# A third staging place for late operand steps, an earlier first split for the next super, and the w_in sums on VectorE in place of GpSimd

### What is the reference?

```python
scores = scale * q_c @ k_c.transpose(...)          # chunks of 64, head_dim 64
x = softmax(scores) @ v_c                          # reshaped to 2304 x 512
h = x @ w_in;  x = (h - tanh(h)) @ w_out           # first MLP
h = x @ w_in2; out = (h * tanh(softplus(h))) @ w_out2   # second MLP
```

### What was edited?

Late steps (the last seven) go over three staging places instead of two and then one; the third lies in the second part of g_hi and g_lo. Unit 2 waits for all stores from that place. The sums of w_in's operands move from GpSimd to VectorE. The first part of the next super's first pair is split during the last pair of this super, and its other two parts after unit 3 instead of unit 7.

```diff
-STEP_PLACE = [0 if k >= EARLY_STEPS + 4 else k % 2 for k in range(len(STEPS))]
+STEP_PLACE = [k % 2 for k in range(EARLY_STEPS)] + [0, 2, 1, 0, 2, 0, 2]
@@
+        o_hi.append(g_hi[:, :, :].rearrange("p a n -> p (a n)")[:, WIDE:2 * WIDE])
+        o_lo.append(g_lo[:, :, :].rearrange("p a n -> p (a n)")[:, WIDE:2 * WIDE])
@@ GpSimd
-            def add_in(n):
-                pool.wait_ge(in_lo_done, 3 * n + 1)
-                add_blocks(raw_in(n), in_sums, 4 * n)
...
-                    if 2 <= j + 1 < PAIRS:
-                        add_in(PAIRS * s + j + 1)
...
-                if s + 1 < SUPERS:
-                    add_in(PAIRS * (s + 1))
-                    add_in(PAIRS * (s + 1) + 1)
@@ ScalarE, in_hi
                     elif s > 0 and j < 2:
-                        act.wait_ge(product_ready, 7 * PAIRS * s)
+                        act.wait_ge(product_ready, 7 * (PAIRS * s - 1 + j))
@@ ScalarE, unit_hi
+                if u == 2:
+                    act.wait_ge(step_stored[2], stored_before(len(STEPS), 2))
@@ ScalarE, the supers
+                    if j == PAIRS - 1 and s + 1 < SUPERS:
+                        in_hi(n + 1, 0)
...
                     if more and at == 3:
-                        in_hi(after, 0)
+                        in_hi(after, 1)
+                        in_hi(after, 2)
...
-                    if more and at == 7:
-                        in_hi(after, 1)
-                        in_hi(after, 2)
@@ VectorE
+            def add_in(n):
+                a22, a11, a12, a21 = (raw_in(n)[:, i * BLOCK:(i + 1) * BLOCK] for i in range(4))
+                dve.wait_ge(in_lo_done, 3 * n + 1)
+                dve.tensor_tensor(a22, a21, a22, ALU.add).then_inc(in_sums, 1)
+                dve.wait_ge(in_sums, 4 * n + 1)
+                dve.tensor_tensor(a21, a11, a21, ALU.subtract).then_inc(in_sums, 1)
+                dve.wait_ge(in_sums, 4 * n + 2)
+                dve.tensor_tensor(a11, a22, a11, ALU.subtract).then_inc(in_sums, 1)
+                dve.wait_ge(in_sums, 4 * n + 3)
+                dve.tensor_tensor(a12, a12, a11, ALU.subtract).then_inc(in_sums, 1)
@@ VectorE, the supers
                     take_sum(n, M2)
+                    if 2 <= j + 1 < PAIRS:
+                        add_in(n + 1)
...
                     keep_c21(n)
+                    if j == PAIRS - 1 and s + 1 < SUPERS:
+                        in_lo(n + 1, 0)
+                        add_in(n + 1)
                     if s == 0 and j > 0:
                         step_lo(EARLY_STEPS + j - 1)
...
                     if more and at == 3:
-                        in_lo(after, 0)
+                        in_lo(after, 1)
+                        in_lo(after, 2)
...
                     if more and at == 19:
                         in_lo(after + 1, 0)
+                        add_in(after + 1)
```

More of the change, by code:

```diff
@@ L330, in build @@
         y_kept, y_moved = sem("y_kept"), sem("y_moved")
-        raw_loaded, step_stored = [[sem(f"{n}{r}") for r in range(2)] for n in ("raw_loaded", "step_stored")]
+        raw_loaded, step_stored = [[sem(f"{n}{r}") for r in range(3)] for n in ("raw_loaded", "step_stored")]
         weight_sums, token_sums = sem("weight_sums"), sem("token_sums")
@@ L451, in _ @@
                     store_step(STEP_AT[GROUPS - 1, f])
-                if f in PREP_AT and PREP_AT[f][1] == 0:
-                    add_in(PREP_AT[f][0])
             pool.wait_ge(step_lo_done, EARLY_STEPS)
@@ L506, in load_tokens @@
             def load_tokens(s, i):
-                for place in range(2):
+                for place in range(3 if s == SUPERS - 1 else 2):
                     sp.wait_ge(step_stored[place], stored_before(LAST_TOKEN_STEP[s] + 1, place))
@@ L699, in step_hi @@
                 place = STEP_PLACE[k]
-                if k > 1:
+                if stored_before(k, place) > 0:
                     act.wait_ge(step_stored[place], stored_before(k, place))
@@ L977, in mlp1_group @@
                         in_lo(*PREP_AT[f])
+                        if PREP_AT[f][1] == 0:
+                            add_in(PREP_AT[f][0])
                 split_g_lo(FT * g + FT - 1)
@@ L1086, in _ @@
                     if more and at == 3:
-                        in_lo(after, 0)
+                        in_lo(after, 1)
+                        in_lo(after, 2)
                     if at // QUADS == 1:
                         t2(s, at % QUADS)
-                    if more and at == 7:
-                        in_lo(after, 1)
-                        in_lo(after, 2)
                     if at // QUADS == 2:
```

### What does the profiler show before the change?

The page is one execution under the profiler, slowest core; times in us unless marked ns, Lnnn a source line. Parts: engine busy times, 40 slices in busy tenths (PEclk is TensorE's granted clock), DMA queues, the critical chain, the costliest instruction groups (busy, mean ns, idle before and its releaser), DMA issues.

```text
span 804.5 us, 13075 instructions
## 1 busy us (share of the span) xinstructions
PE 785.7 (98%) x5132; PEld 727.6 (90%) x5132; DVE 494.8 (62%) x709; ACT 365.2 (45%) x583; POOL 216.5 (27%) x275
## 2 busy tenths in 40 slices
PE   8999999999999999999999996999999999999998
PEld 7999999988888888888889885999999999999998
DVE  6866655564446554435542775787466886576874
ACT  4544443433334333334333664645365644466543
POOL 2430344403330323305320563302143202232000
PEclk9999999999999999999999999999999999999999
DMA  7653266434343353403546435698425697423683
GB/s 262 211 170 124 89 203 204 150 115 136 128 157 114 105 171 114 148 1 119 187 166 192 174 133 207 232 403 322 144 78 184 216 409 284 150 75 110 205 268 129
DMA packets 50956, 140.58 MB, mean 175 GB/s; under 512 B 7504, under 2 KB 15440, under 8 KB 50896
## 3 DMA queue, kind: packets, MB, share of 16 engines
q1 hardware_dynamic: 39648, 96.75, 34.7%
q0 software_dynamic: 11104, 42.74, 15.3%
q10 hardware_dynamic: 144, 0.26, 0.1%
HBM read 99.88 MB, written 35.91 MB: 169 GB/s over the span
## 4 chain that ended last, share of the span: by engine, by line
PE 86%; DVE 6%; DMA 2%; POOL 2%; ACT 1%; issue 1%; SPq 1%; DVEq 0%; ACTq 0%
PE psum L1221 8%; PE psum L1222 8%; PE psum L1223 8%; PE psum L1208 8%; PE psum L1209 7%; PE psum L1210 7%; PE psum L1353 6%; PE psum L1355 6%; PE psum L1354 6%; PE psum L1317 6%; PE psum L1319 6%; PE psum L1318 6%; PE psum L1165 1%; DMA t_lo<-o 1%; PE psum L1131 1%
## 5 line engine op out<-in xcount | busy, mean ns | idle before, releaser
L921 DVE TENSOR_TENSOR pool_words<-psum,pool_words 128x512 f32<-128x512 f32 (+1 forms) x80 | 50.6, 632 | 111.4 <-ACT pool_words L667 111.4
L1221 PE MATMUL psum<-g_hi,w_hi 128*128 128x512 f32 (+1 forms) x320 | 117.6, 367 | 0.1
L1223 PE MATMUL psum<-g_hi,w_lo 128*128 128x512 f32 (+1 forms) x320 | 117.5, 367 | 0.0
L1222 PE MATMUL psum<-g_lo,w_hi 128*128 128x512 f32 (+1 forms) x320 | 117.5, 367 | 0.0
L1208 PE MATMUL psum<-x_hi,w_hi 128*128 128x512 f32 (+1 forms) x300 | 111.9, 373 | 0.0
L1210 PE MATMUL psum<-x_hi,w_lo 128*128 128x512 f32 (+1 forms) x300 | 110.3, 368 | 0.0
L1209 PE MATMUL psum<-x_lo,w_hi 128*128 128x512 f32 (+1 forms) x300 | 110.2, 367 | 0.0
L1317 PE MATMUL psum<-w_hi 128*128 128x384 f32 x288 | 98.4, 342 | 10.7 <-ACT pool_words L777 8.6
L667 ACT ACTIVATE pool_words<-psum 128x512 f32<-128x512 f32 (+1 forms) x80 | 44.3, 553 | 134.4 <-PE psum L1210 124.4
L1319 PE MATMUL psum<-w_hi,w_lo 128*128 128x384 f32 x288 | 97.5, 339 | 0.0
L1318 PE MATMUL psum<-w_lo,w_hi 128*128 128x384 f32 x288 | 97.5, 339 | 0.0
(11 more groups left out here) (144 smaller groups left out, 1585.5 us busy)
## 6 DMA issues: line engine op xcount, KB each, us to landing
w_hi<-s_hi SPq DMA_DIRECT2D x42, 512.0 KB, 5.7
w_lo<-s_lo SPq DMA_DIRECT2D x42, 512.0 KB, 7.2
w_hi<-t_hi SPq DMA_DIRECT2D x18, 384.0 KB, 6.4
w_lo<-t_lo SPq DMA_DIRECT2D x18, 384.0 KB, 7.7
w_hi_words<-w SPq DMA_DIRECT2D x11, 512.0 KB, 3.4
w_lo_words<-w SPq DMA_DIRECT2D x11, 512.0 KB, 3.5
pool_words<-qT SPq DMA_DIRECT2D x18, 256.0 KB, 4.1
pool_words<-v SPq DMA_DIRECT2D x18, 256.0 KB, 4.8
```

Of the source, the lines that this page charges most:

```text
L1221: pe.matmul(ps, w_hi[:, 1, cols], g_hi[:, s, here], start=f == 0, stop=False)
L1222: pe.matmul(ps, w_hi[:, 1, cols], g_lo[:, s, here], start=False, stop=False)
L1223: mm = pe.matmul(ps, w_lo[:, 1, cols], g_hi[:, s, here], start=False, stop=f == FT - 1)
```

### What were the times without the change?

| | before |
|---|---|
| median of 3 runs | 806.36 us (805.9 to 807.44) |
| the profiled execution: time, span | 806.29 us, 804.5 us |
| TensorE busy | 785.7 us (98%) |
| VectorE busy | 494.8 us (62%) |
| ScalarE busy | 365.2 us (45%) |
| GpSimd busy | 216.5 us (27%) |
| DMA, mean | 175 GB/s, 140.58 MB |

### Faster or slower?

New time over old: 1.0049, so close to no change.

| | before | after |
|---|---|---|
| median | 805.9 us (805.27 to 807.44, 7 runs) | 809.65 us (808.8 to 811.71, 7 runs) |
| ratio to before | | 1.0049, 95% interval 1.0036 to 1.0063 |
| span of the profiled execution | 804.5 us | 809.1 us |

The account below looks back on a forecast made before the run. TensorE was taken to be held by what feeds it in super 0: 16.5 us lost before, 2.5 + 7 + 2.5 = 12 after, so 4.5 gained. Forecast 802.0 us, range 798.5 to 806.5.

Parts of the forecast that it names:

- 16.5 us lost in super 0's products before: TensorE from 445 to 508 us, held by what feeds it: 10.7 us idle, the rest at a lower granted clock.
- 2.5 us still lost there, with VectorE nearly full: Super 0's pairs after the change: VectorE's four added operations per pair, 0.4 us each, nearly fill it; together 2.5 us lost.
- A new stall of about 7 us at unit 2: Unit 2 waits for the last step's store until T + 11.3 us; units 0 and 1 occupy TensorE until T + 4.2.
- The landing of the store: Last step's store before unit 2: 4.6 us from issue to landing, a median.
- The end of the last step: VectorE after super 0's products: copy 0.5 us, next super's first split 0.9, sums 1.6, last step 0.95.
- slower case: VectorE loses 1.5 us a pair in super 0, last store lands in 9 us beside loads: about 809 us; slower 0.14.
- 2.5 us for the clock after it: TensorE after unit 2's stall: lower clock costs perhaps 2.5 us more, as after the old stall.
- The earlier split worth at most half a microsecond for each super: Splitting earlier for the next supers gains at most half a microsecond each, the size of the waits there.
- The sum: 16.5 us lost before, 2.5 + 7 + 2.5 = 12 after, so 4.5 us gained.

### Why was the prediction wrong?

A super is 768 of the second MLP's tokens: 8 pairs of products with w_in, then 28 units with w_out. A token step makes one operand of the last super and stages it in SBUF, from where GpSimd stores it. The stage lengths below are those of the profiled executions.

**The main cause.** The changed kernel is 0.49% slower (1.0036 to 1.0063) because its last token step is staged in a place that is also unit 2's operand place: ScalarE may not write unit 2's operand before that step's store has landed, so that TensorE idles 12.24 us behind unit 1 of super 0. With the order of the places altered for four steps, so that the last step lies elsewhere, and nothing else changed, the kernel took 800.21 us, 0.9917 of the time before (0.9904 to 0.993). The three places without the move of the sums and the earlier split already brought a stall of 6.3 us; the earlier split ahead of the last step and the loads ahead of its store made it 12.24. The stall and the slow clock behind it (12.3 + 2.4 us) outweigh what the three places and the sums win in the products of super 0 (63.8 us in place of 74.7).

**16.5 us lost in super 0's products before: right.** They took 74.7 us. Undisturbed, the products of super 1 took 58.4 us, 16.3 less.

**2.5 us still lost there, with VectorE nearly full: too small by 3.1 us.** The products took 63.8 us, 5.6 over the 58.2 of super 1 in the changed kernel. The forecast priced VectorE's four sums by their own time, 0.4 us each, and that was right (0.42). It left out that GpSimd still does sums for the tokens of super 2, three of them in the same moment as the first of VectorE's four. VectorE's then takes 2.28 us (the others 2.27 and 2.31) in place of 0.42, next to GpSimd's 1.85:

```profile
450.91 1.85 POOL L410 TENSOR_TENSOR pool_words<-pool_words 128x768 f32<-128x768 f32 x1
...
450.78 2.28 DVE L857 TENSOR_TENSOR w_lo_words<-w_lo_words 128x256 f32<-128x256 f32 x1
```

It ends at 453.06, right behind GpSimd's at 452.76, and GpSimd's 1.85 us is the median of its line in this trace: VectorE's was held, the time was not shared. The Trainium skill, "SBUF — State Buffer", section "SBUF: two separate sides", states that the port pair of VectorE and GpSimd is an exclusive lock held for the whole instruction, for VectorE operations with two SBUF inputs too; the trace agrees that one waits for the other's whole time, with these numbers. Which of the two was first is not to be read from it: VectorE's recorded start lies 0.13 us ahead of GpSimd's. With GpSimd's four sums cut to 16 of 384 columns the products fell to 60.2 us: 3.6 of the 5.6 us are this hold. The other 2.0 us fit the forecast's reason, that VectorE is nearly full; it was busy 33.48 of the 36 us from 447 to 483 us with these sums cut, and 35.06 in the changed kernel, the holds counted as busy. No run takes that load alone away, so this part is not shown. The hold stood in the trace of before as well, where an operation of 0.55 us took 3.11 beside two of GpSimd's:

```profile
450.71 3.11 DVE L1025 TENSOR_TENSOR w_hi_words<-w_hi_words 128x384 f32<-128x384 f32 x1
...
450.87 1.84 POOL L412 TENSOR_TENSOR pool_words<-pool_words 128x768 f32<-128x768 f32 x1
452.66 0.74 POOL L370 TENSOR_TENSOR w_lo_words<-w_lo_words 128x256 f32<-128x256 f32 x1
```

**A new stall of about 7 us at unit 2: the mechanism was right, the size was not; this is the largest miss.** It was 12.24 us. The forecast had unit 2 start 11.3 us after the end of the products (its own terms add up to 11.45); it was 16.6. The wait for the store was seen, and two terms of that sum were too small:

- The landing of the store, put at 4.6 us, the median of stores made during the products. This store took 8.0 us. Once unit 1 is used, 4.3 us after the end of the products, SyncE issues four loads, 1.8 MB together; the store, at 503.34 us, came behind them (501.14 to 502.45). With these loads held back until it had landed, it took 3.2 us and the kernel 803.64 us, 0.9961 of before. The loads thus cost 4.8 us of landing; against the 4.6 forecast the term was short by 3.4.
- The end of the last step, put at 4.0 us behind the products (copy, next super's first split, four sums, the step). It was 5.7, since VectorE came to the end of the products with a backlog: it began that copy 1.6 us after unit 0 had started.

The forecast knew that loads follow unit 1 (they stand in its slower case, "lands in 9 us beside the loads of the next super"), but as a tail. The times were there to compare: by its own sum the second of the two stores was issued some 4.5 us behind the products, and the loads from 4.2 on. With the last step done ahead of the next super's split, the store went out ahead of the loads, landed in 4.9 us, and the kernel took 804.06 us, 0.9962 of before.

**2.5 us for the clock after it: right.** Units 2 and 3 took 6.7 us in place of 4.3. The first 16 matmuls behind the stall start 0.32 us apart, at the lower level of 1.2 GHz, and 0.17 at 2.4 GHz from 518.6 us on. 16 times 0.15 us is 2.4 us. Over the stall and these matmuls the granted clock (the last column but two) was 0.55:

```profile
507.00:520.00 13.00, 6.65 (x24) 6.65 (x25) 6.75 (x9) 4.19 (x6) 0.00 (x0) 0.55 0.27 104
```

**The earlier split worth at most half a microsecond for each super: wrong in sign at super 0, and no gain seen at super 1.** At super 0 the split stands ahead of VectorE's last step. Put in by itself on top of VectorE's sums with the old places it made 804.37 us into 808.66. With the last step moved ahead of it and into place 0 the kernel took 798.09 us with it and 796.75 without it, but the intervals of their ratios overlap. The units of super 1, where there is no store to wait for, took 59.1 us before and 59.8 after; but with VectorE's sums alone they took 59.5, and in the kernels with the split between 59.3 and 60.3, so that what the split itself does there stays open. The waits it was to remove were 0.5 us each.

**The sum.** Forecast: 16.5 - 12 = 4.5 us gained. Measured in the span: 4.6 lost. Of the difference of 9.1 us, 3.1 are the products and 5.3 the start of unit 2; the rest, 0.7, is as much as the units of super 1 grew by, which the forecast left out.

**The slower case came out in its number, 809 us, and only half in its mechanism.** Its second half, the last store landing in 9 us beside the loads, came (8.0 us). Its first half had VectorE's saturation eat the gain in the products, 1.5 us a pair, and that did not: the products kept 10.9 us of it. That 809 was met is luck. The sums on VectorE alone made the kernel faster (0.9971). But they are worth little (1.8 us with the last step in place 0): up to the start of pair 6, counted from 0, the kernels before and after are level (482.1 and 482.0 us). 10.7 of the 10.9 us come in the last two pairs, where the old place made ScalarE wait 6.9 us.

**The better version.** The last step in place 0, VectorE's sums, no earlier split, and the late token sums on VectorE: 795.48 us, 0.9849 (0.983 to 0.9867). Of that, the places alone, in the better order, give 0.9887 (798.58 us). Moving the token sums gave 1.3 us, but not in the products, where pairs with a sum grew shorter and the others longer (63.7 us in all against 63.8). That fits VectorE's own load setting the pace there once GpSimd is out of the way: it was busy 33.47 of the 36 us from 447 to 483 us. Where the 1.3 us come from in detail stays open, as does the spread over the stages of the 4.3 us that the earlier split cost with the old places.

### What carries over to other kernels?

When a staging buffer is moved into a place that has a later use, put the last write elsewhere: work out when the last store from it lands and who wants the place next. Price that landing with the transfers that are issued around it, by comparing the two issue times to a microsecond, and not by the median of another stage. Before moving two-input work from GpSimd to VectorE, look for what GpSimd keeps: here each of its operations that met a two-input one of VectorE's cost VectorE up to the whole of GpSimd's time, and it shows as a long operation, not as a wait.

### What did the runs show of the hardware?

- A store of 384 KB (the second of a pair) from GpSimd's queue landed in 3.2 us alone, 4.8 to 4.9 us when issued 0.3 to 0.5 us ahead of SyncE's four loads, and 8.0 us when issued 0.9 us behind them.
- VectorE's 128x256 sum took 0.42 us alone and 2.28 us when GpSimd's 1.85 us sum ran, and a 128x384 one of 0.55 us took 3.11 beside two of GpSimd's (1.84 and 0.74 us). Cutting GpSimd's sums left each of the eleven sums in that place at 0.426 us or less.
- 12.24 us without a matmul were followed by 16 matmuls at half rate (0.32 us from start to start in place of 0.17), which cost 2.4 us.
